# Weight tiles of the last product: both float parts kept in DRAM and read back, instead of split anew at every step

### Which function is being tuned?

```python
def reference(...):
    attn_out = _attn_ref(q, k, v, proj)            # 2 batches, 8 heads, 768 positions, 64 wide
    x = attn_out -> (1536, 512)
    h = maximum(maximum(x @ w1, x @ w2), x @ w3)   # 512 -> 768
    x = h @ w_out                                  # 768 -> 512
    h = x @ w_in                                   # 512 -> 2048
    g = where(h > 0, h, exp(minimum(h, 0)) - 1)
    return g @ w_out2                              # 2048 -> 512, in fp32
```

### What was edited?

Of the 60 steps, the 16 that use a tile for the first time (`MADE`: steps 0 to 13, 16 and 17 of half 0) split it as before, and SyncE then stores both parts to DRAM (`keep_out`, 2 x 256 KB). The other 44 steps load both parts (2 x 256 KB) straight into the slot's `out_h` and `out_l`; such a load starts when the step three back, which used the slot, is done (`slot_free`), and TensorE waits for it (`out_back`). ScalarE and GpSimd do 16 splits in place of 60. All these transfers are issued by SyncE, in order, with the loads of `w_in`'s parts and the stores of the result. `store(2 * p)` stays behind `load_out` of step 22.

```diff
--- before.py
+++ after.py
@@ -826,6 +826,7 @@
 RESULT = result_steps()
 STEPS_R = len(RESULT)
 FIRST_B = M2 - 2
+MADE = list(range(FIRST_B)) + [FIRST_B + 2, FIRST_B + 3]
 TILES_G = 4
 
 
@@ -869,6 +870,7 @@
         made_h = [in_h[0], place("made_h1", [P, 7, 2 * P], at_mix, FP32R)]
         made_l = [in_l[0], place("made_l1", [P, 7, 2 * P], at_mix + size7, FP32R)]
         in_sums = place("in_sums", [P, 4, 2 * P], at_mix + 2 * size7)
+        kept_out = nc.dram_tensor("kept_out", (M2, 2, P, DM), FP32, kind="Internal").ap()
         kept = nc.dram_tensor("kept_in", (GROUPS, 2, P, 14 * P), FP32, kind="Internal").ap()
         homes = (at_raw, at_wh, at_wl)
         out_raw = [place(f"out_raw{i}", [P, DM], at) for i, at in enumerate(homes)]
@@ -913,6 +915,8 @@
         in_hi = sem("in_hi")
         in_lo = sem("in_lo")
         out_loaded = [sem(f"out_loaded{j}") for j in range(TILES_W)]
+        out_kept = [sem(f"out_kept{j}") for j in range(TILES_W)]
+        out_back = [sem(f"out_back{j}") for j in range(TILES_W)]
         out_hi = sem("out_hi")
         out_lo = sem("out_lo")
         p1_ready = sem("p1_ready")
@@ -958,6 +962,20 @@
             elif p >= 0:
                 eng.wait_ge(r_done, p * (STEPS_R - 1) + i + 1)
 
+        def made_before(j, r):
+
+            return sum(1 for x in MADE if x < r and x % TILES_W == j)
+
+        def back_before(j, r):
+
+            return sum(1 for x in range(r) if x not in MADE and x % TILES_W == j)
+
+        def slot_free(eng, r):
+
+            steps_done(eng, r - TILES_W)
+            if r - TILES_W in MADE:
+                eng.wait_ge(out_kept[r % TILES_W], 32 * made_before(r % TILES_W, r))
+
         def copied(eng, k):
 
             eng.wait_ge(out_copied[0], 2 * k)
@@ -995,10 +1013,24 @@
 
             def load_out(r):
 
-                if r >= TILES_W:
-                    sp.wait_ge(out_lo, r - TILES_W + 1)
-                n = RESULT[r % STEPS_R][0]
-                sp.dma_start(out_raw[r % TILES_W][:], w_out2[n * P:(n + 1) * P, :]).then_inc(out_loaded[r % TILES_W], 16)
+                n, j = RESULT[r % STEPS_R][0], r % TILES_W
+                if r in MADE:
+                    if n >= TILES_W:
+                        sp.wait_ge(out_lo, n - TILES_W + 1)
+                    sp.dma_start(out_raw[n % TILES_W][:], w_out2[n * P:(n + 1) * P, :]
+                                 ).then_inc(out_loaded[n % TILES_W], 16)
+                else:
+                    slot_free(sp, r)
+                    sp.wait_ge(out_kept[MADE[n] % TILES_W], 32 * made_before(MADE[n] % TILES_W, MADE[n] + 1))
+                    for i, x in enumerate((out_h, out_l)):
+                        sp.dma_start(x[j][:].bitcast(FP32), kept_out[n, i, :, :]).then_inc(out_back[j], 16)
+
+            def keep_out(n):
+
+                j = MADE[n] % TILES_W
+                sp.wait_ge(out_lo, n + 1)
+                for i, x in enumerate((out_h, out_l)):
+                    sp.dma_start(kept_out[n, i, :, :], x[j][:].bitcast(FP32)).then_inc(out_kept[j], 16)
 
             def store(k):
 
@@ -1051,23 +1083,30 @@
             load_in(1)
             load_project(3)
             sp.wait_ge(y_ready, KD * CHUNKS)
-            for r in range(2):
+            for r in range(TILES_W):
                 load_out(r)
 
             for p in range(B):
                 for g in range(GROUPS):
                     q = p * GROUPS + g
-                    for r in (2 * g + 2, 2 * g + 3):
-                        load_out(p * STEPS_R + r)
+                    if g:
+                        load_out(p * STEPS_R + 2 * g + 1)
+                        load_out(p * STEPS_R + 2 * g + 2)
+                    if p == 0 and g < GROUPS - 1:
+                        keep_out(2 * g)
+                        keep_out(2 * g + 1)
                     if q + 2 < B * GROUPS:
                         load_in(q + 2)
-                for r in range(2 * GROUPS + 2, STEPS_R):
+                for r in range(2 * GROUPS + 1, STEPS_R):
                     load_out(p * STEPS_R + r)
+                    if p == 0 and r == FIRST_B + 4:
+                        keep_out(M2 - 2)
+                        keep_out(M2 - 1)
                     if r == FIRST_B + 8:
                         store(2 * p)
                 if p == 0:
-                    load_out(STEPS_R)
-                    load_out(STEPS_R + 1)
+                    for r in range(TILES_W):
+                        load_out(STEPS_R + r)
                 store(2 * p + 1)
             sp.wait_ge(stored, 2 * B * TILES_B * 16)
 
@@ -1100,11 +1139,12 @@
                 pool.tensor_tensor(made_l[g % 2][:, 3:7, :], in_sums[:],
                                    made_h[g % 2][:, 3:7, :].bitcast(FP32), ALU.subtract).then_inc(in_lo, 1)
 
-            def out_low(r):
-
-                pool.wait_ge(out_hi, r + 1)
-                pool.tensor_tensor(out_l[r % TILES_W][:], out_raw[r % TILES_W][:],
-                                   out_h[r % TILES_W][:].bitcast(FP32), ALU.subtract).then_inc(out_lo, 1)
+            def out_low(n):
+
+                j = MADE[n] % TILES_W
+                pool.wait_ge(out_hi, n + 1)
+                pool.tensor_tensor(out_l[j][:], out_raw[n % TILES_W][:], out_h[j][:].bitcast(FP32),
+                                   ALU.subtract).then_inc(out_lo, 1)
 
             def experts_low(m):
 
@@ -1138,8 +1178,8 @@
             in_low(7)
             project_low(2)
             project_low(3)
-            for r in range(B * STEPS_R):
-                out_low(r)
+            for n in range(M2):
+                out_low(n)
 
         def scalar(act):
             def split_hi(j, at, cols):
@@ -1179,11 +1219,11 @@
                 act.wait_ge(in_sum, 4 * (g + 1))
                 act.activation(made_h[g % 2][:, 3:7, :], in_sums[:], ACT.Copy).then_inc(in_hi, 1)
 
-            def out_high(r):
-
-                act.wait_ge(out_loaded[r % TILES_W], 16 * (r // TILES_W + 1))
-                steps_done(act, r - TILES_W)
-                act.activation(out_h[r % TILES_W][:], out_raw[r % TILES_W][:], ACT.Copy).then_inc(out_hi, 1)
+            def out_high(n):
+
+                act.wait_ge(out_loaded[n % TILES_W], 16 * (n // TILES_W + 1))
+                slot_free(act, MADE[n])
+                act.activation(out_h[MADE[n] % TILES_W][:], out_raw[n % TILES_W][:], ACT.Copy).then_inc(out_hi, 1)
 
             def below(tile, h):
 
@@ -1260,8 +1300,9 @@
                     act.activation(first, xzy(q, 0), ACT.Copy).then_inc(p1_done, 1)
                     if g:
                         last_high(q - 1)
-                    out_high(p * STEPS_R + 2 * g)
-                    out_high(p * STEPS_R + 2 * g + 1)
+                    if p == 0 and g < GROUPS - 1:
+                        out_high(2 * g)
+                        out_high(2 * g + 1)
                     act.wait_ge(x_ready, q + 1)
                     below(4 * q, xzy(q, 0))
                     exponent(4 * q)
@@ -1276,18 +1317,16 @@
                     exponent(4 * q + 2)
                     g_high(4 * q + 2, g2h[:, 2 * g, :])
                 last_tile(q)
-                out_high(p * STEPS_R + 2 * GROUPS)
+                if p == 0:
+                    out_high(M2 - 2)
                 last_high(q)
                 if p == 0:
+                    out_high(M2 - 1)
                     act.wait_ge(p4_ready, GROUPS)
-                for r in range(2 * GROUPS + 1, STEPS_R):
-                    out_high(p * STEPS_R + r)
-                    if r == FIRST_B + 6:
-                        copy_out(2 * p)
-                    if p == 0:
-                        at = r - 2 * GROUPS - 1
-                        if at < MIXES:
-                            mix_high(1, 0, 2, 2 * MIXES, at, at + 1, KD * CHUNKS)
+                    mix_high(1, 0, 2, 2 * MIXES, 0, 3, KD * CHUNKS)
+                copy_out(2 * p)
+                if p == 0:
+                    mix_high(1, 0, 2, 2 * MIXES, 3, MIXES, KD * CHUNKS)
                 copy_out(2 * p + 1)
 
         def vector(dve):
@@ -1437,7 +1476,10 @@
 
                 p, (n, blocks) = r // STEPS_R, RESULT[r % STEPS_R]
                 q = p * GROUPS + n // 2
-                pe.wait_ge(out_lo, r + 1)
+                if r in MADE:
+                    pe.wait_ge(out_lo, n + 1)
+                else:
+                    pe.wait_ge(out_back[r % TILES_W], 32 * back_before(r % TILES_W, r + 1))
                 w_h, w_l = out_h[r % TILES_W], out_l[r % TILES_W]
                 for l in blocks:
                     if l == 0:
```

### What did one profiled run look like?

How to read it: one execution, slowest core, us unless ns; L and a number is a source line. 1 busy time by engine, 2 the same in 40 slices (tenths; PEclk the granted TensorE clock), 3 DMA queues, 4 the chain that set the end, 5 groups by cost and what they waited for, 6 DMA issues and landing times.

```text
span 737.2 us, 10327 instructions
## 1 busy us (share of the span) xinstructions
PE 713.3 (97%) x3565; PEld 629.5 (85%) x3565; DVE 408.4 (55%) x699; ACT 439.9 (60%) x887; POOL 383.8 (52%) x345
## 2 busy tenths in 40 slices
PE   7899999999999999999999999999999999999998
PEld 5799998999998878888888888889998888999876
DVE  6768888989888864332223210655555715565500
ACT  4498989989899883243232222566666535656632
POOL 6277889888888883167646432022122552212154
PEclk8699999999999999999999999999999999999999
DMA  7656366563663010346456335146556544656143
GB/s 150 145 126 134 84 133 137 117 131 73 146 168 89 1 43 1 100 145 198 135 165 220 137 122 221 42 151 242 179 216 220 166 139 146 243 173 232 39 142 101
DMA packets 71068, 102.33 MB, mean 139 GB/s; under 512 B 29528, under 2 KB 52776, under 8 KB 71016
## 3 DMA queue, kind: packets, MB, share of 16 engines
q1 hardware_dynamic: 69160, 101.27, 47.1%
q10 hardware_dynamic: 1856, 0.40, 0.3%
HBM read 65.02 MB, written 17.83 MB: 112 GB/s over the span
## 4 chain that ended last, share of the span: by engine, by line
PE 72%; ACT 15%; issue 5%; DVE 4%; POOL 3%; ACTq 0%; DVEq 0%; POOLq 0%
PE banks L783 13%; PE banks L785 13%; PE banks L784 13%; ACT probs L398 5%; PE banks L1454 5%; PE banks L1455 5%; PE banks L1456 5%; ACT p_hi L399 4%; PE banks L692 3%; PE banks L663 2%; PE banks L694 2%; PE banks L693 2%; PE banks L677 2%; PE banks L678 2%; POOL p_lo L332 2%
## 5 line engine op out<-in xcount | busy, mean ns | idle before, releaser
L332 POOL TENSOR_TENSOR p_lo<-probs,p_hi 128x384 fp32r<-128x384 f32 x192 | 197.9, 1049 | 54.2 <-ACT p_hi L399 53.1
L1106 POOL TENSOR_TENSOR out_l<-out_raw,out_h 128x512 fp32r<-128x512 f32 x60 | 79.2, 1335 | 193.2 <-ACT out_h L1186 193.2
L534 DVE TENSOR_REDUCE half_max<-banks 128x1 f32<-128x384 f32 x192 | 99.5, 548 | 28.2 <-PE banks L663 27.5
L398 ACT ACTIVATE probs<-banks 128x384 f32<-128x384 f32 x192 | 95.0, 495 | 28.7 <-PE banks L678 23.0
L399 ACT ACTIVATE p_hi<-banks 128x384 fp32r<-128x384 f32 x192 | 94.9, 494 | 0.0
L783 PE MATMUL banks<-xh,wh 128*128 128x512 f32 x216 | 84.2, 390 | 0.2 <-DVE total L605 0.2
L784 PE MATMUL banks<-xl,wh 128*128 128x512 f32 x216 | 84.1, 389 | 0.0
L785 PE MATMUL banks<-xh,wl 128*128 128x512 f32 x216 | 84.1, 389 | 0.0
L783 PE MATMUL banks<-mix_hi,in_h 128*128 128x384 f32 x224 | 76.2, 340 | 3.0 <-ACT sums L1260 1.6
L785 PE MATMUL banks<-mix_hi,in_l 128*128 128x384 f32 x224 | 75.2, 336 | 0.0
L784 PE MATMUL banks<-mix_lo,in_h 128*128 128x384 f32 x224 | 75.1, 335 | 0.0
(11 more groups left out here) (161 smaller groups left out, 1702.8 us busy)
## 6 DMA issues: line engine op xcount, KB each, us to landing
out_raw<-in_moe_w_out SPq DMA_DIRECT2D x60, 256.0 KB, 2.8
in_h<-kept_in SPq DMA_DIRECT2D x16, 896.0 KB, 4.6
in_l<-kept_in SPq DMA_DIRECT2D x16, 896.0 KB, 6.5
operands<-wh SPq DMA_DIRECT2D x36, 384.0 KB, 6.9
raw<-in_moe_w SPq DMA_DIRECT2D x18, 256.0 KB, 4.9
in_raw<-in_moe_w_in SPq DMA_DIRECT2D x16, 256.0 KB, 7.0
kept_in<-in_h SPq DMA_DIRECT2D x4, 896.0 KB, 3.7
kept_in<-in_l SPq DMA_DIRECT2D x4, 896.0 KB, 6.6
```

The source lines that it names most:

```text
L332: pool.tensor_tensor(p_lo[:, at, :], probs[:, step % RING, :], p_hi[:, at, :].bitcast(FP32), ALU.subtract).then_inc(pl_done, 1)
L398: act.activation(probs[:, step % RING, :], scores, ACT.Exp, scale=SCALE)
L534: dve.tensor_reduce(half_max[:, m % 2, n // 2, n % 2:n % 2 + 1], bank[:, 0:HALF], AX.X, ALU.max).then_inc(mx_read, 1)
L1106: pool.tensor_tensor(out_l[r % TILES_W][:], out_raw[r % TILES_W][:], out_h[r % TILES_W][:].bitcast(FP32), ALU.subtract).then_inc(out_lo, 1)
```

### How long did it take before?

| what | value |
|---|---|
| time, median of 3 runs | 738.13 us (738.08 to 738.28) |
| profiled execution | 738.97 us, span 737.2 us |
| TensorE matmul busy | 713.3 us (97%), mean granted clock 0.986 |
| ScalarE busy | 439.9 us (60%) |
| GpSimd busy | 383.8 us (52%) |
| `out_high`, ScalarE, 60 copies | 36.4 us, 624 ns each |
| `out_low`, GpSimd, 60 subtractions | 79.2 us, 1335 ns each |
| DMA | 102.33 MB, mean 139 GB/s |

### What happened to the run time?

Change in run time: +1.6%.

The changed kernel takes 749.45 us (746.48 to 753.29, six runs) and the kernel before, measured beside it, 737.88 us (737.03 to 738.28): a ratio of 1.0159, 95% interval 1.0129 to 1.0189. It is 11.6 us slower, outside the predicted range.

What follows compares the result with a forecast made beforehand. TensorE, busy for 97% of the span, was taken to bound the kernel. From 738.1 us, 1.9 us of removed waits and 1.4 us added by the result's stores gave 738.1 - 1.9 + 1.4 = 737.6 us, range 735.3 to 741.5 us.

Steps and rivals of the forecast that it cites:

- TensorE bounds the kernel, and the splits ran beside it, so that their removal gives back only the waits: Whole kernel: TensorE busy 97% of the span, 44 splits ran almost wholly beside it; gain about 1.9 us.
- the wait at half 1's step 16: Before step 16 of half 1: a 1.41 us wait that goes, as the step now reads its parts back.
- The 0.4 us at half 0's step 23: Third TensorE wait for GpSimd's low parts, about 0.45 us, counted as going; the prediction names no step for it.
- The wait of 1.42 us at half 0's step 16: Before step 16 of half 0: stays, as the tile is still made there behind the same ScalarE activations.
- The stores of the parts, in groups of more than 20 us, have room: Added stores of the split parts: they fit in groups of more than 20 us, with no cost in the sum.
- A pair of loads needs about 3.6 us, 0.3 less than the lead of two steps: Back-to-back steps: 512 KB needs 2.3 + 1.3 = 3.6 us, some 0.3 us under the limit.
- Steady steps: Back-to-back steps of 2.08 us each: their loads just hold, with little slack.
- The three stores of the result between the loads of steps 22 and 23 cost 0.7 us in each half: Each half: 768 KB, about 2 us of transfer, gets between these loads; TensorE loses about 0.7 us.
- The way to the other side: Twelve last steps per half: pair needs 4.5 us, 4 us lost, about 742 us; slower by over 0.2%: chance 0.31.

### Why was the prediction wrong?

The forecast was 737.6 us and the kernel took 749.45. The main cause is one that the forecast did not have: the change also moves loads of raw tiles in half 0 one group later in SyncE's queue. Each group then splits a tile whose load was issued at its own start, behind 1.75 MB of `w_in`'s parts; these tiles landed 6.7 us after their issue. Behind the same parts they had taken 6.5 to 7.0 us in the kernel before, which did no harm as long as they were for the next group. Now ScalarE stood still for raw tiles for 11.9 us, against 3.7 before, and TensorE lost 5.3 us in groups 2, 4 and 6 and 1.2 us more up to step 18. The kernel before with this order and nothing else of the change took 744.57 us, 6.2 us more than its 738.38; the changed kernel with the old order took 742.61 us, 6.8 us less than 749.45, and in its trace TensorE lost nothing in these groups. What is left then, 4.6 us over the kernel before, is the price of the read-back among the back-to-back steps, less its gain. The trace kept of it, of its fastest execution (741.13 us), shows 1.9 us of that: 3.6 us lost and 1.7 gained.

Point by point. The lag is how much later the same matmul starts in the changed kernel than in the kernel before.

- **TensorE bounds the kernel, and the splits ran beside it, so that their removal gives back only the waits: right.** ScalarE lost 25 us of work and GpSimd 59, and the gain in the changed kernel's trace is the wait at half 1's step 16 (1.6 us of the lag, 1.7 up to step 17). The 0.4 us at half 0's step 23 is hidden there by the new wait. With the old order and only one part read back per step, both show (1.6 and 0.6 us of the lag), and the kernel takes 735.87 us against 738.38. The wait of 1.42 us at half 0's step 16 stayed, as said.
- **"The stores of the parts, in groups of more than 20 us, have room": the step that failed.** The groups were put at no cost on this ground. For the stores themselves that came out: without any of them the kernel still took 747.55 us, and the DMA engines' busy share over half 0's groups was 0.72. But the reason had a wrong number, as a group of half 0 takes 11.5 to 13.3 us in the kernel before and not more than 20. And the order of the other loads in the groups, plain in the diff (2g + 1 and 2g + 2 in place of 2g + 2 and 2g + 3), is not in the forecast at all, nor what an engine that works in order does behind a late tile. That missing term measured 6.2 us alone in the kernel before.
- **A pair of loads needs about 3.6 us, 0.3 less than the lead of two steps: about right in size, too small as a margin.** The low part was issued 0.36 us after the high part and landed 3.1 us later (median), 3.5 us together. Steady steps mostly ran without a wait. But single pairs came later: in that of half 1's step 29 the low part landed 4.5 us after its own issue.
- **The three stores of the result between the loads of steps 22 and 23 cost 0.7 us in each half: mis-sized.** The lag grew by 3.5 us in half 0 (a wait of 2.31 us where 0.42 had been, then 1.6 us at a granted clock of 0.50) and by 2.2 us in half 1. An estimate from the trace's rows, made afterwards, comes nearer: a pair each 2.04 us is 0.52 MB / 2.04 us = 257 GB/s, and the full engines moved 327 and 355 GB/s in two stretches around the wait, say 350. So 0.79 MB of stores fill the queue for 0.79 / 350, or 2.2 us, and only the 90 GB/s to spare work that off, over some 8 us. Of the 2.2 us 0.3 hide in the slack, and 1.9 are left for TensorE to wait; measured are 1.9 and 2.0 us of lag at step 23 of the two halves. With these stores moved behind the half's loads the kernel took 745.59 us, 3.9 less; with half the bytes per load, the stores in place and the old order of the raw tiles no wait for the read-back was left. So it takes the stores and the doubled loads together.
- **The way to the other side was named as a pair that needs 4.5 us in steady steps: not what happened.** It gave the right sign, but its mechanism explains only the last 1.0 us, at half 1's step 29.

With the old order of the raw tiles and the result's stores behind all loads of a half, the changed kernel took 739.79 us, still 1.8 us over the 737.97 of the kernel before. Some 0.8 us of that is the last copies, which then wait for the moved stores. The rest, late single pairs in the last three steps, was seen but not isolated.

The Trainium skill, in "DMA: Bandwidth & Descriptors", section "Queues, rings and completion order", says that the descriptors of SyncE's transfers are taken in ring order on each DMA engine. The trace agrees: the 256 KB tiles behind 1.75 MB landed after 6.7 us, and no sooner with the 8 MB of stores of the parts taken out.

The Trainium skill's same page, in "Issuing engines are not separate DMA queues", says that transfers issued from different engines run on the same 16 DMA engines and interleave. By that, another issuing engine would add no rate for the stores of the result. Whether the loads would get past these stores if another engine issued them, no run here shows; only the move in time was tried.

### What carries over to other kernels?

When a change rewrites the order of loads on a queue, list for each load what stands ahead of it and which group needs it, in both kernels; a load moved past a large one is a change of its own, even if its bytes and waits stay the same. Where loads run at a steady rate, estimate that a burst between them delays the next load by its full transfer time, of which only the slack is hidden, and that the queue is back at its old state only after the burst's bytes over the spare rate (full rate less demand). Trading 512 KB of reads for two elementwise operations that already ran beside TensorE gains only their rare waits, here 2.5 us at most, and doubles the rate at which the queue must keep up.

### What did the runs show of the hardware that was not expected?

- The clock fell after a short wait, in one execution. TensorE stood idle for 2.31 us, 0.02 us busy from 596.3 to 598.6, and from 599.9 to 603.2 us the granted clock was 0.50. After waits of 2.02 us (the kernel without stores of the parts, same step), 1.85 us (half 1's step 23) and 1.67 us (the kernel with the raw tiles a group earlier) it stayed at 1.00.
- SyncE took longer to issue the transfers right behind the three stores: 1.03 and 0.92 us for the pair of half 0's step 23, against 0.32 and 0.43 us for a pair before them. The DMA engines were full then (a busy share of 1.01 and 369 GB/s from 592.5 to 594.6 us). That this is the reason is the nearest reading, and no run tests it.
- A load landed late on almost idle engines. For the last step the chain of the changed kernel has 4.52 us for one low part, and just before its end the DMA engines were nearly free; what held it stays open:

```profile
738.53 4.52 DMA out_l<-kept_out
```

```profile
741.90:743.10 1.20, 0.33 (x3) 0.01 (x1) 0.00 (x0) 0.00 (x0) 0.00 (x0) 1.00 0.04 14
```

- The start of the last stage moved by up to 2.1 us between the traced executions (473.2 to 475.3 us), before any instruction that the change touches, which is why the lags above are counted from group 1.
